# Expert up products over 256 packed keys per batch instead of 512 features, with a 7-product scheme dropped

**Trace summary.** How to read it: one execution, slowest core, us unless ns; L and a number is a source line. 1 busy time by engine, 2 the same in 40 slices (tenths; PEclk the granted TensorE clock), 3 DMA queues, 4 the chain that set the end, 5 groups by cost and what they waited for, 6 DMA issues and landing times.

```text
span 1236.2 us, 18523 instructions
## 1 busy us (share of the span) xinstructions
PE 1226.8 (99%) x6343; PEld 1081.3 (87%) x6343; DVE 849.9 (69%) x1409; ACT 536.7 (43%) x1159; POOL 392.1 (32%) x477
## 2 busy tenths in 40 slices
PE   8999999999999999999999999999999999999998
PEld 6888899999999999999999999998898888888887
DVE  6645586777666677766666666667877787777767
ACT  3322244444444445444444444434544445354434
POOL 2100045666555566655555555520000000000000
PEclk9999999999999999999999999999999999999999
DMA  8321011122111111211122221110000000100011
GB/s 311 112 78 73 1 34 68 68 68 68 68 68 68 68 62 59 68 68 68 68 86 86 86 86 68 68 51 18 18 34 12 23 32 3 34 1 1 34 68 52
DMA packets 20538, 74.44 MB, mean 60 GB/s; under 512 B 2304, under 2 KB 2304, under 8 KB 19072
## 3 DMA queue, kind: packets, MB, share of 16 engines
q1 hardware_dynamic: 20480, 73.71, 16.9%
HBM read 68.98 MB, written 4.72 MB: 60 GB/s over the span
## 4 chain that ended last, share of the span: by engine, by line
PE 97%; DVE 2%; ACT 0%; issue 0%; POOL 0%; POOLq 0%; DVEq 0%
PE bank L821 9%; PE bank L820 9%; PE bank L819 9%; PE bank L788 8%; PE bank L785 8%; PE bank L787 8%; PE bank L757 5%; PE bank L749 5%; PE bank L747 5%; PE bank L748 5%; PE bank L759 5%; PE bank L758 5%; PE bank L702 1%; PE bank L686 1%; PE bank L704 1%; PE bank L703 1%
## 5 line engine op out<-in xcount | busy, mean ns | idle before, releaser
L1439 DVE SCALAR_TENSOR_TENSOR acc<-bank,pn,acc 128x512 f32<-128x512 f32 x252 | 180.8, 746 | 89.7 <-PE bank L821 89.5
L479 POOL TENSOR_TENSOR op_sum<-quad_up_raw 128x256 f32<-128x256 f32 x84 | 83.5, 994 | 371.3 <-PE bank L788 251.0
L819 PE MATMUL bank<-quad_down_hi,part_hi 128*128 128x512 f32 x504 | 197.2, 391 | 0.0
L821 PE MATMUL bank<-quad_down_hi,part_lo 128*128 128x512 f32 x504 | 196.8, 390 | 0.0
L820 PE MATMUL bank<-quad_down_lo,part_hi 128*128 128x512 f32 x504 | 196.6, 390 | 0.0
L1049 ACT ACTIVATE quad_down_hi<-quad_down_raw 128x512 fp32r<-128x512 f32 x84 | 52.9, 629 | 252.2 <-PE bank L821 252.2
L485 POOL TENSOR_TENSOR op_lo<-op_sum,op_hi 128x256 fp32r<-128x256 f32 x168 | 126.1, 782 | 0.0
L1397 DVE TENSOR_TENSOR bank<-bank,part_copy 128x384 f32<-128x384 f32 x126 | 71.4, 566 | 78.9 <-PE bank L788 78.0
L747 PE MATMUL bank<-x_hi,up_hi 128*128 (+2 forms) x320 | 117.8, 368 | 0.0
L749 PE MATMUL bank<-x_hi,up_lo 128*128 (+2 forms) x320 | 117.6, 368 | 0.0
L748 PE MATMUL bank<-x_lo,up_hi 128*128 (+2 forms) x320 | 117.5, 367 | 0.0
(11 more groups left out here) (140 smaller groups left out, 2555.1 us busy)
## 6 DMA issues: line engine op xcount, KB each, us to landing
quad_up_raw<-quad_up SPq DMA_DIRECT2D x42, 512.0 KB, 3.2
quad_down_raw<-quad_down SPq DMA_DIRECT2D x42, 512.0 KB, 3.2
stage<-weights SPq DMA_DIRECT2D x14, 512.0 KB, 3.2
qT<-q_t SPq DMA_DIRECT2D x4, 1152.0 KB, 7.3
vS<-v_s SPq DMA_DIRECT2D x4, 1024.0 KB, 6.1
kT<-k_t SPq DMA_DIRECT2D x3, 1152.0 KB, 6.7
out<-acc SPq DMA_DIRECT2D x3, 1024.0 KB, 4.3
out<-acc SPq DMA_DIRECT2D x6, 256.0 KB, 2.0
```

What stands on the lines that cost most here:

```text
L819: nc.tensor.matmul(to, s_hi, w_hi, start=(f == 0), stop=False)
L821: mm = nc.tensor.matmul(to, s_lo, w_hi, start=False, stop=(f == 1))
L1439: nc.vector.scalar_tensor_tensor(out=acc[:, i, :], in0=bank[:, n % 4, :], scalar=prob[:, i, expert:expert + 1], in1=acc[:, i, :], op0=ALU. ...
```

**Timings so far.**

| what | value |
|---|---|
| median of three runs | 1238.57 us (1238.5 to 1238.89) |
| profiled execution | 1238.33 us, span 1236.2 us |
| busy: TensorE, VectorE, ScalarE, GpSimd | 1226.8, 849.9, 536.7, 392.1 us |
| granted TensorE clock | 9 tenths or more in all 40 slices, 1.00 in every stretch asked for |
| group 0 with attention | first up matmul at 30.26 us, last down matmuls begun at about 177 us |
| TensorE busy in 50:75, 75:100, 100:125 us | 24.78, 25.00, 25.00 us |
| VectorE busy in the same stretches | 13.70, 13.44, 11.17 us |
| VectorE, one second-softmax reduce, subtract, multiply (96x512) | 684, 687, 820 ns |
| VectorE, one low part of a hidden slice (128x384), group 0 | 554 ns |
| chain that ended last | PE 97%, DVE 2% |

**Computes.**

```python
# q, k, v: 4 batches x 8 heads x 576 tokens x 64; p: 32 packed queries per head
vp = softmax(p @ k.T / 8) @ v                 # 32 x 64 per batch and head
x  = softmax(q @ vp.T / 8) @ vp               # 576 x 64 per batch and head
x  = x.transpose(0, 2, 1, 3).reshape(2304, 512)
for e in range(4):                            # w1: 512 x 1024, w2: 1024 x 512 per expert
    out += prob[:, e:e+1] * (maximum(x @ w1[e], 0) @ w2[e])
h = out @ w_in                                # 512 x 2048
y = (h - tanh(h)) @ w_out                     # 2048 x 512, float32
```

**Change tried.** The up product of an expert group is regrouped. Before, `x = a2 @ vp` was formed (attend) and then multiplied by W1. After, `wp = vp @ W1` is formed for each batch (256 keys by 512 hidden features), split into high and low, and the up product is `a2 @ wp` over 256 keys. In groups 1 to 7 one product serves two batches, whose keys fill the two halves of 128 rows; in group 0 each batch is formed alone. Two of the six token tiles span two batches and are done as two pieces of 192 columns. The seven-product scheme, its sums and the attend matmuls are gone. The second scores come out with keys on partitions, and VectorE turns their 32x32 blocks before and after the softmax, in place of the TensorE transposes.

```diff
-    def attend(b, u):
-        ...
-        for pair in range(PAIRS):
-            g, hh = pair // 2, pair % 2
-            mm = nc.tensor.matmul(bank[:, X_BANK[min(b, 1)][u][hh], g * UT:(g + 1) * UT],
-                                  pp[b % 2][64 * hh:64 * hh + 64, g, :],
-                                  a2T[n % 2][64 * hh:64 * hh + 64, g, :], start=True, stop=True)
+    def weight_product(s, pair, to):
+        ...
+        nc.tensor.matmul(to, p_hi, up_hi[0][:, pair, :], start=True, stop=False)
+        nc.tensor.matmul(to, p_hi, up_lo[0][:, pair, :], start=False, stop=False)
+        nc.tensor.matmul(to, p_lo, up_hi[0][:, pair, :], start=False, stop=True).then_inc(w_formed, 1)
+    def up(tile, f, to):
+        parts = pieces(tile)          # one piece of 384 tokens, or two of 192 of two batches
+        for b, first, width, column in parts:
+            tokens = slice(first, first + width)
+            dest = to[:, column:column + width]
+            for g in range(KEY_TILES):                      # KEY_TILES = 2
+                w_hi, w_lo = wp_hi[b][:, g, f * P:(f + 1) * P], wp_lo[b][:, g, f * P:(f + 1) * P]
+                nc.tensor.matmul(dest, w_hi, a2_hi[b][:, g, tokens], start=(g == 0), stop=False)
+                nc.tensor.matmul(dest, w_hi, a2_lo[b][:, g, tokens], start=False, stop=False)
+                mm = nc.tensor.matmul(dest, w_lo, a2_hi[b][:, g, tokens], start=False,
+                                      stop=(g == KEY_TILES - 1))
+    def expert_tile(group, par, tile):
+        ...
+        for f in range(SLICES):
+            pe.wait_ge(h_split, step - SLICES + f + 1)
+            up(tile, f, bank[:, H_BANK + f, 0:TILE])
+        for f in range(SLICES):
+            for at_slice, of_group, s, pair in weight_products(group, tile):
+                if at_slice == f:
+                    ...
+                    weight_product(s, pair, bank[:, WP_LATER_BANK, :])
+            ...
+            pe.wait_ge(h_split, step + f + 1)
+            for j in range(BLOCKS):
+                ...
+                down(par, f, j)
     def scores2(b, u):
-        for k in range(2):
-            for pair in range(PAIRS):
-                c = 2 * u + k
-                mm = nc.tensor.matmul(
-                    bank[0:SC, S2_BANK[min(b, 1)][u], k * 256 + pair * 64:k * 256 + (pair + 1) * 64],
-                    qT[min(b, 1)][:, pair, c * SC:(c + 1) * SC], pp_t[b % 2][:, pair, :],
-                    start=True, stop=True)
+        for pair in range(PAIRS):
+            mm = nc.tensor.matmul(
+                bank[rows_of(b, pair), S2_BANK[min(b, 1)][u], (pair // 2) * UT:(pair // 2 + 1) * UT],
+                pp_t[b % 2][:, pair, :], qT[min(b, 1)][:, pair, u * UT:(u + 1) * UT], start=True, stop=True)
     def shift2(b, u):                                       # VectorE
+        nc.vector.transpose(a.rearrange("p k m -> p (k m)"),
+                            bank[:, S2_BANK[min(b, 1)][u], 0:2 * UT]).then_inc(s2_turned, 1)
         ...
-FIRST_STAGE = {0: -11, 1: -3, 2: 10, 3: 23}
-STAGES_OF_BATCH = 13
+FIRST_STAGE = {1: -1, 2: 10, 3: 21}
+STAGES_OF_BATCH = 11
```

More of the change, by code:

```diff
@@ L60 @@
 WIDE_H_BANK = (6, 7, 4, 5)
[L61 to L69, removed]
-FIRST_STAGE = {0: -11, 1: -3, 2: 10, 3: 23}
-STAGES_OF_BATCH = 13
[L75 to L94, removed]
+FIRST_TURN_TILE = 2
+EARLY_TURNS = 3 * (TILES - FIRST_TURN_TILE)
 FFN_TURNS = 3
@@ L101, in stages_at, with pieces, rows_of, pair_bank @@
     return [(b, half_step - f) for b, f in FIRST_STAGE.items() if 0 <= half_step - f < STAGES_OF_BATCH]
-def build_program(nc, q_t, k_t, v_s, v_r, p_t, probs, weights, quad_up, quad_down, out):
+def pieces(tile):
+    (b0, u0), (b1, u1) = divmod(2 * tile, UNITS), divmod(2 * tile + 1, UNITS)
+    if b0 == b1:
+        return [(b0, u0 * UT, 2 * UT, 0)]
+    return [(b0, u0 * UT, UT, 0), (b1, u1 * UT, UT, UT)]
+def rows_of(batch, pair):
+    half = (pair % 2) ^ (batch % 2)
+    return slice(64 * half, 64 * half + 64)
+def pair_bank(step):
+    return (3, 4, 5, 3)[step]
+def product_index(group, s, pair):
+    return ((group - 1) * 2 + s) * PAIRS + pair
+def build_program(nc, q_t, k_t, v_s, v_r, p_t, probs, weights, out):
     ctx = ExitStack()
@@ L150, in build_program @@
[L150 to L156, removed]
@@ new lines, in build_program @@
+        sq = [sb(f"sq{i}", "hidden", (2 * SLICES + i) * hb, [P, WIDE]) for i in range(2)]
+        th = [sb(f"th{i}", "hidden", (2 * SLICES + 2 + i) * hb, [P, WIDE]) for i in range(2)]
+        ts_ = [sb(f"ts{i}", "hidden", i * hb, [P, WIDE]) for i in range(SLICES)]
+        scratch = 4096
+        a2b = KEY_TILES * SEQ * 4
+        wpb = KEY_TILES * GROUP_F * 4
+        zone = [scratch + b * 2 * (a2b + wpb) for b in range(BATCH)]
+        assert zone[BATCH - 1] + 2 * (a2b + wpb) == 2 * KD * TOKENS * 4
@@ L313, in ffn_steps_before, with steps_before @@
             return (group - MOE_GROUPS) * WIDE_STEPS + tile * SLICES
[L315 to L322, removed]
+        def steps_before(group, tile):
+            if isinstance(group, int) and group >= MOE_GROUPS:
+                return GROUP_STEPS * MOE_GROUPS + ffn_steps_before(group, tile)
+            return group * GROUP_STEPS + tile * SLICES
         def first_block(tile):
@@ L328, in first_block, with blocks_before, x_part, x_block @@
             return tile * WIDE_BLOCKS
-        def bank_freed(group, tile, j):
-            return blocks_before(group, tile) + (j + 1 - REST_BLOCKS if j < REST_BLOCKS else j + 1 - WIDE_BLOCKS)
-        A, B, C, DD = 4, 6, 7, 5
-        PRODUCT_BANK = (B, C, B, C, B, A, B)
-        FIRST_OF_BANK = (0, 1, 5)
-        def quad_blocks_before(q):
-            return ALL_BLOCKS + CHUNK_BLOCKS * q
-        def splits_before_quad(q):
-            return GROUP_STEPS + H_PARTS * q
-        def turn_bank(i):
-            return 3 if i < 2 * CHUNK_BLOCKS else i % 2
+        def blocks_before(group, tile):
+            if isinstance(group, int) and group >= MOE_GROUPS:
+                return group * ALL_BLOCKS + first_block(tile)
+            return group * ALL_BLOCKS + tile * BLOCKS
+        def x_part(tile, width, low, kd):
+            return first_block(tile) * P * 2 * KD + (low * KD + kd) * width
+        def x_block(i, low):
+            tile = min(i // WIDE_BLOCKS, WIDE_TILES)
+            width = WIDE
+            if tile == WIDE_TILES:
+                tile += (i - WIDE_TILES * WIDE_BLOCKS) // REST_BLOCKS
+                width = REST
+            start, j = x_part(tile, width, low, 0), i - first_block(tile)
+            return x_turned[:, start:start + KD * width].rearrange("p (c t) -> p c t", c=KD)[:, :, j * P:(j + 1) * P]
+        def turn_bank(i):
+            return WP_LATER_BANK if i < EARLY_TURNS else i % 2
+        def up_half(group):
+            return group % 2 if group >= MOE_GROUPS else 0
+        def weight_products(group, tile):
+            if tile < 2:
+                return [(2 * i, group, 1, 2 * tile + i) for i in range(2)]
+            if tile >= TILES - 2 and not (isinstance(group, int) and group + 1 == MOE_GROUPS):
+                return [(2 * i, group + 1, 0, 2 * (tile - TILES + 2) + i) for i in range(2)]
+            return []
+        def early_turns(group, tile):
+            if isinstance(group, int) and group == MOE_GROUPS - 1 and tile >= FIRST_TURN_TILE:
+                return [3 * (tile - FIRST_TURN_TILE) + i for i in range(3)]
+            return []
         block = ctx.enter_context(nc.Block())
@@ L428, in _ @@
-            with sp.Fori(1, QUADS) as h:
-                load_quad(h, h)
-            with sp.Fori(0, QUADS) as h:
-                load_quad(h + QUADS, h)
-            for h in range(QUADS):
-                load_quad(2 * QUADS + h, h)
-                if ROW_QUAD - 1 <= h < ROW_QUAD - 1 + 2 * SLICES:
-                    load_raw(h - ROW_QUAD + 1)
-            sp.wait_ge(op_low, PRODUCTS * ALL_QUADS)
-            sp.wait_ge(quad_down_low, 2 * ALL_QUADS)
+            for b in range(1, BATCH):
+                load_k(b)
+                load_v(b)
+                load_q(b)
@@ L438, in _ @@
+            sp.wait_ge(row_split, SLICES)
             for slot in range(STAGES):
-                load_row(2, slot, slot)
+                load_row(1, slot, slot)
             for row in range(STAGES, SLICES):
                 sp.wait_ge(row_split, SLICES + row - 1)
-                load_row(2, row, row % STAGES)
-            for group in range(3, 5):
+                load_row(1, row, row % STAGES)
+            for group in range(2, GROUPS):
                 for row in range(SLICES):
-                    sp.wait_ge(row_split, (group - 1) * SLICES + row - 1)
+                    sp.wait_ge(row_split, group * SLICES + row - 1)
@@ L635, in attention_stage, with keep_busy @@
                     scores2(b, 0)
-                if i in (7, 9, 11):
-                    turn_a2(b, (i - 7) // 2)
-                if i in (8, 10, 12):
-                    attend(b, (i - 8) // 2)
```

(162 more changed lines are left out.)

800 lines of the change are left out of this document (258 added, 542 removed).

**Forecast.** TensorE was taken to bound the kernel almost everywhere, so its stream was summed: 81 us less in groups 1 to 7, 18 less in group 0, 2 more at the start, 97 us less in all: 1141 us, range 1120 to 1163.

**After the run.** Run time went down by 5.1%.

The kernel takes 1176.21 us (median of four runs, 1171.0 to 1177.46) against 1238.53 us before, measured beside it: the ratio is 0.9489, with a 95% interval of 0.9459 to 0.9519. That is 62.3 us less. Forecast were 1141 us, which is 97.5 us less, and 1176.21 lies outside the range of 1120 to 1163 us. The profiled execution of the kernel after took 1175.25 us; its four runs lie up to 6 us apart.

The account below looks back on a forecast made before the run.

Parts of the forecast that it names:

- 576 us for the seven groups: Expert groups 1 to 7: seven of 81.3 us, about 10 us of turning, less 2.7 us; 81 us less than 657.5.
- The choice of 0.107 us for 192 columns: Up matmuls of expert groups: start spacing taken from eight full weight loads, not the extrapolated 0.093 us; 10.3 us a group.
- The term that failed: group 0: Group 0: net 30 us less for TensorE, 12 us given back for waits, so 18 us less in the sum.
- 12 us back for waits behind VectorE: Group 0: VectorE works in order and products wait for their low parts, so 12 of the 30 us are lost.
- 23, 13 and 6 us less 13: TensorE in group 0: loses up matmuls 23, attend and transposes 13, second scores 6; gains 13 us of weight products.
- about 26 us per batch: VectorE in group 0: two turns per unit and four low parts per batch, against some 29 us of TensorE.
- The start: Before the first up product: a start 2 us longer.
- The feared case: VectorE's chain stretches group 0's stages, expert tiles wait at boundaries; some 100 us of waits, about 1243 us; chance of slower 0.04.

**Why the forecast had the way right and the size wrong.**

**Main cause of the result.** The kernel takes 62.3 us less because expert groups 1 to 7 became 78 us shorter (657.5 to 579.4 us), while group 0, in which the attention of the later batches runs between the expert matmuls, became 16 us longer (147.4 to 163.4 us). The last network is within 1 us of what it was.

**The gain, as forecast.** TensorE's stream sets expert groups 1 to 7 before and after, and it is shorter. Per group 252 up matmuls of 384 columns became 96 of 384 columns, 96 of 192 columns and 24 of 512 columns for the weight products, with the same 216 down matmuls. By the spacings of the trace (0.173, 0.111 and 0.227 us) this is an estimated 10.9 us a group, 76 us for seven; with 2.7 us for products of group 1 that group 0 forms, 79 us, and 78 are measured. The 252 already had the saving of seven products instead of eight (288). The forecast counted and priced the stream in this way and came to 576 us for the seven groups. With the weight products of these groups cut to one short matmul each and all splits left, the kernel took 1147.12 us instead of 1176.21: 52 products cost 29 us, 0.56 us each net, as their columns say, and the splits hold TensorE up for no more than one wait of 0.9 us. The choice of 0.107 us for 192 columns, from the rate of full weight loads rather than 0.093 us from the columns, was nearly right: 0.111 us is measured, and the 0.004 us on 672 matmuls are 2.7 of the 3.4 us missed.

**The term that failed: group 0.** The forecast took 30 us of TensorE's work out, gave 12 us back for waits behind VectorE, and so had group 0 shrink from 147.4 us to about 129. It grew to 163.4 us. Three parts of the 34 us can be told apart, each an estimate. TensorE sat idle for 29.9 us; the 1.7 us of before and the 12 allowed make 13.7 (16 us). Some 14 us of its busy time went to a clock at half speed, for which the sum had no term. And its work at full clock was some 120 us, not 116 (4 us), of which 1 us is a slip in the sum: the forecast's own terms for the work taken out, 23, 13 and 6 us less 13, make 29 and not 30. The amount of VectorE's work was forecast well, about 26 us per batch; it was busy for 98.0 us in group 0 in all. The forecast also knew that VectorE works in order and that products wait for their low parts. What it had wrong is what these waits cost: it weighed VectorE's work against TensorE's, 29 us per batch, and put 12 us on the rest without laying out the order. VectorE's work needs results of TensorE and ScalarE in between, and TensorE needs a low part or a freed bank at fixed places. VectorE was busy for 98 of the 163 us, a share of 60%, and its share before was 61%, when TensorE was idle for 1.7 us only.

**What the runs showed in its place.** In group 0, moving the scaling of each tile's three blocks and two low parts of each batch's weights ahead in VectorE's and ScalarE's programs, with no work left out, brought 1176.21 down to 1161.43 us. Cutting VectorE's 32x32 turns short, in the kernel's own order, brought 1167.46 us for 8 us less work in group 0. The new order together with both the turns and the low parts of two batches' weights cut short brought 1151.93 us. So most of the loss in group 0 comes from VectorE's chain: the place of work in its queue, and then the instructions that the change put there. Whether these cost by filling VectorE or by making the chain longer is not told apart, as the work cut lies on the chain.

**The clock.** Keeping TensorE busy with idle turns ahead of ten of its waits held the granted clock at 1.00 and gave 1167.03 us, 9.2 us less, with nothing else changed. On top of the better order, idle turns ahead of five waits gave nothing in all (1161.27 against 1161.43 us): group 0 was 2.0 us shorter and began 1.9 us later, for a reason that stays open. The lower clock is a second price of the same idle time and not a cause of its own, and its 14 us and the waits do not add up.

**The start.** Two us more were forecast before the first up product; it begins at 30.2 us in both kernels. With 34 us more in group 0, 3.4 us more in the expert groups and 2 us less at the start the forecast of 1141 us comes to 1176 us, against 1175.25 us in the profiled execution.

**The feared case** was that waits on VectorE take 100 us and make the kernel slower, at 1243 us. It had the right engine, but only for group 0: idle time and clock cost some 44 us there, and the expert groups, where the next tile's up products cover the splits, had 1 us idle in 579.

**What to carry to other kernels.**

Where a stage interleaves two streams, the work of the helper engine is not slack until its order is laid beside the consumer's: list for each wait of the busy engine what stands ahead of the awaited item in the helper's program. When work is taken off the bounding engine in such a stage, the helper's chain can become the bound well below full use (here at 60%), and the sum needs a term for the clock after idle time. Work that another engine waits for next, such as freeing a bank, belongs ahead of work whose reader is further away.

**What the runs showed that was not expected.**

TensorE's granted clock was down to 0.50 after some of its idle stretches in group 0, as after those that ended at 110.2, 143.2 and 179.4 us (4.4, 3.8 and 2.6 us long), and the starts of 512-column matmuls then lie 0.43 us apart; after two others, which ended at 61.6 and 102.3 us (3.0 and 3.3 us long), it was 1.00. The low clock cost an estimated 14 us of busy time in group 0. Holding the clock up took 9.2 us off the kernel in its own order, and only 2.0 us off group 0 once VectorE's late items had been moved ahead.

A low part of 64 rows by 512 columns, read from PSUM, took VectorE 689 ns, as much as one of 128 rows by 512 columns that reads SBUF alone (690 ns). The weight splits are done for one batch's 64 rows at a time, so two of them take twice as long as one of 128 rows probably would; that was not tried.
